# The expert chosen at the eighth pair of chunks goes first, with four of its tiles beside the last pairs of attention

**Profiler page.** The page is one execution under the profiler, slowest core; times in us unless marked ns, Lnnn a source line. Parts: engine busy times, 40 slices in busy tenths (PEclk is TensorE's granted clock), DMA queues, the critical chain, the costliest instruction groups (busy, mean ns, idle before and its releaser), DMA issues.

```text
span 1336.4 us, 26652 instructions
## 1 busy us (share of the span) xinstructions
PE 1239.8 (93%) x8897; PEld 1145.7 (86%) x8898; DVE 880.5 (66%) x1976; ACT 460.6 (34%) x975; POOL 443.0 (33%) x375
## 2 busy tenths in 40 slices
PE   4899999992999999999999999299999999999998
PEld 3787878772899999999999998299999999999997
DVE  6888888855778778778778778344444444444433
ACT  3555655642222222222222222332323323232321
POOL 8567787734614415060617600410101101010000
PEclk9999999996999999999999999699999999999999
DMA  8233433214413131313223320210101101010000
GB/s 304 67 102 125 136 119 110 69 49 153 181 69 136 47 135 41 141 54 122 94 91 109 127 109 21 80 36 19 36 21 34 54 1 54 18 35 18 0 19 18
DMA packets 36174, 105.44 MB, mean 79 GB/s; under 512 B 4992, under 2 KB 20352, under 8 KB 33664
## 3 DMA queue, kind: packets, MB, share of 16 engines
q1 hardware_dynamic: 26928, 55.62, 12.3%
q0 software_dynamic: 8592, 47.98, 10.2%
q10 hardware_dynamic: 576, 0.79, 0.2%
HBM read 77.83 MB, written 26.54 MB: 78 GB/s over the span
## 4 chain that ended last, share of the span: by engine, by line
PE 74%; DVE 8%; POOL 7%; issue 5%; ACT 4%; DMA 1%; another core or an unknown queue 0%; DVEq 0%; ACTq 0%; SPq 0%; POOLq 0%
PE pD L1529 13%; PE pD L1594 9%; PE pA L1594 9%; PE pS L1553 9%; PE pA L1553 8%; PE pA L1607 6%; PE pA L1343 5%; PE pA L1529 4%; PE pS L1607 3%; PE pA L1540 2%; PE pX L1509 1%; DVE W L974 1%; POOL fT L523 1%; POOL prods L558 1%; PE pD L1379 1%
## 5 line engine op out<-in xcount | busy, mean ns | idle before, releaser
L1204 DVE STREAM_TRANSPOSE pA<-pD 32x128 f32<-32x128 f32 x448 | 148.9, 332 | 54.1 <-PE pD L1529 47.9
L1284 DVE TENSOR_TENSOR gs<-pD,sig 128x384 f32<-128x384 f32 x96 | 53.5, 557 | 196.9 <-ACT sig L910 196.8
L1204 DVE STREAM_TRANSPOSE pA<-pA 32x128 f32<-32x128 f32 x432 | 143.6, 332 | 45.3 <-PE pA L1529 39.2
L692 POOL DMA_INDIRECT pair<-y_sorted,y_row x48 | 50.2, 1046 | 365.1 <-DVE z L1263 278.3
L858 ACT ACTIVATE hidH<-pA 128x512 fp32r<-128x512 f32 x110 | 66.0, 600 | 268.0 <-DVE pA L1204 263.2
L1343 PE MATMUL pA<-W 64*128 64x128 f32 x1920 | 141.8, 288 | 17.2 <-DVE W L974 11.5
L1529 PE MATMUL pD<-we,xsH 128*128 x498 | 155.5, 393 | 0.4 <-issue 0.4
L1343 PEld LDWEIGHTS pA<-W 64*128 64x128 f32 x1920 | 119.6, 191 | 36.5 <-DVE W L974 17.8
L1553 PE MATMUL pS<-we,hidH 128*128 x448 | 117.8, 344 | 2.4 <-DVE hidL L1211 2.0
L974 DVE TENSOR_TENSOR W<-W,prods 128x512 f32<-128x512 f32 (+1 forms) x120 | 97.8, 821 | 32.7 <-PE pA L1343 26.3
L910 ACT ACTIVATE sig<-pD 128x384 f32<-128x384 f32 x96 | 47.3, 492 | 208.4 <-PE pA L1594 208.2
(11 more groups left out here) (207 smaller groups left out, 2842.9 us busy)
## 6 DMA issues: line engine op xcount, KB each, us to landing
stage<-w POOLq DMA_DIRECT2D x14, 1536.0 KB, 8.8
qk<-qk_t SPq DMA_DIRECT2D x24, 512.0 KB, 3.7
xs<-x_sorted SPq DMA_DIRECT2D x55, 192.0 KB, 2.4
y_sorted<-yo SPq DMA_DIRECT2D x55, 192.0 KB, 1.9
fT<-f_t SPq DMA_DIRECT2D x12, 512.0 KB
vN<-v_n SPq DMA_DIRECT2D x24, 256.0 KB, 2.8
out<-fin SPq DMA_DIRECT2D x8, 576.0 KB, 2.8
stage<-w SPq DMA_DIRECT2D x2, 1536.0 KB, 13.7
```

Source lines behind the costliest of these rows:

```text
L692: pool.indirect_dma_start(out=pair[:, j, k], out_offset=None, in_=y_sorted[:, :], in_offset=bass.IndirectOffsetOnAxis(ap=y_row[:, t * TS + ...
L1204: ins = dve.transpose(by_32[1][32 * q:32 * (q + 1), :, i], by_32[0][32 * i:32 * (i + 1), :, q])
L1284: dve.tensor_tensor(gs[:], pD[:, f % 2 * 512:f % 2 * 512 + TT], sig[f % 2][:], ALU.mult).then_inc(s_u, 1)
```

**Old kernel.**

| what | value |
|---|---|
| time, median of 3 | 1334.63 us |
| the profiled execution: time, span | 1338.19 us, 1336.4 us |
| TensorE busy | 1239.8 us (93%) |
| VectorE busy | 880.5 us (66%) |
| ScalarE busy | 460.6 us (34%) |
| GpSimd busy | 443.0 us (33%) |
| mean granted TensorE clock | 0.978 |

**Task.**

```python
for t in range(S):                       # attention, per head
    state = f[:, :, t, :, None] * state + einsum('bhd,bhe->bhde', k[:, :, t], v[:, :, t])
    y[:, :, t] = einsum('bhd,bhde->bhe', q[:, :, t], state)
x = y.transpose(0, 2, 1, 3).reshape(3072, 384)

noisy = x @ w_gate + log1p(exp(x @ w_noise)) * noise
top2 = the two largest of each row of noisy; top2_w = softmax over the two
for e in range(8):
    rows whose first or second choice is e:
        out[rows] += top2_w * (relu(x[rows] @ w1[e]) @ w2[e])     # 384 -> 1024 -> 384

xn = out / sqrt(mean(out * out) + 1e-6) * rms_g
result = (silu(xn @ w_gate2) * (xn @ w_val2)) @ w_out2            # 384 -> 1536 -> 384
```

**Patch.** At the end of step 10 the pairs 0 to 7 have been counted. VectorE takes the expert with the most rows so far, and SyncE loads that expert's weights (instead of expert 0's at the start). The others keep their order behind it, so the table, the rows of the result and GpSimd's weight loads go through a permutation (`turn`). Since 8 pairs have 4096 of these rows, the expert with the most of them has at least 512, which is four full tiles: these four need no table, and their rows have been scattered. Steps 12 to 14 of the pipeline are written out by hand with the four tiles (`early`) between their parts. The early tiles use other banks: the hidden part lies in `pS` and `pA[1]`, both halves of it are transposed by TensorE (later tiles have the second half transposed by VectorE), and the output goes to `pA[1]`. There are 55 slots in all, as before. In step 11 the split of the first half of the weights stands among the pair's work. SyncE clears the rows behind all eight regions, where ScalarE did four of them.

```diff
+EARLY = 4
+FIRST_PAIR = 7
...
+        def early(t):
+            return t.i is None and t.c < EARLY
         def y_bank(t):
+            if early(t):
+                return pA[1][:, 0, 0:DM]
             return pS[:, 0:DM] if t.par == 0 else pA[1][:, 0, 0:DM]
         def hidden_bank(t, h):
+            if early(t):
+                return pA[1][:, 1] if h else pS[:]
             return pA[1][:, 1] if h and t.par else pD[:, h * HF:(h + 1) * HF]
...
-            for n in range(3):
+            for n in range(EARLY, EARLY + 3):
                 body(Tile(n))
-            with eng.Fori(0, (SLOTS - 7) // 4) as i:
-                for c in range(3, 7):
+            with eng.Fori(0, (SLOTS - EARLY - 7) // 4) as i:
+                for c in range(EARLY + 3, EARLY + 7):
                     body(Tile(c, i))
@@ SyncE
-            sp.dma_start(stage1[:], w1[0]).then_inc(s_stage, 16)
-            sp.dma_start(stage2[:], w2[0]).then_inc(s_stage, 16)
             pairs(body)
-            sp.wait_ge(s_tab, TAB_COUNT)
-            clear_rows(sp, range(0, E, 2))
+            sp.wait_ge(s_most, 3)
+            e = sp.value_load(first_i[0:1, 0:1], min_val=0, max_val=E - 1)
+            sp.dma_start(stage1[:], w1[bass.ds(e, 1)].rearrange("a p c -> (a p) c")).then_inc(s_stage, 16)
+            sp.dma_start(stage2[:], w2[bass.ds(e, 1)].rearrange("a p c -> (a p) c")).then_inc(s_stage, 16)
             for s in s_sc:
-                sp.wait_ge(s, 64 * (NP // 4))
+                sp.wait_ge(s, 64 * 2)
+            for n in range(EARLY):
+                load_early(Tile(n), e)
...
+            store_rows(Tile(0))
+            sp.wait_ge(s_tab, TAB_COUNT)
+            clear_rows(sp, range(E))
+            for s in s_sc:
+                sp.wait_ge(s, 64 * (NP // 4))
+            sp.wait_ge(s_zero, 16 * E)
+            sp.wait_ge(s_tab, TAB)
+            wait_alone(sp, s_tx, 1)
+            load_rows(Tile(4))
@@ ScalarE
+            def high_weights(k, h):
+                if k == 0 and h == 0:
+                    act.wait_ge(s_a[0], FILLS * (NP - 1) + 1)
+                    act.wait_ge(s_a[1], FILLS * (NP - 1) + 1)
+                    act.wait_ge(s_w, NT)
+                    act.wait_ge(s_prod, FILLS * NP)
+                    act.wait_ge(s_stage, 32)
+                c = slice((4 * k + h) * WE // 2, (4 * k + h + 1) * WE // 2)
+                act.copy(we[:, c], (stage1, stage2)[k][:, h * WE // 2:(h + 1) * WE // 2]).then_inc(s_split0, 1)
...
+                if k == NP - 1:
+                    high_weights(0, 0)
...
+                if k == NP - 1:
+                    high_weights(0, 1)
@@ VectorE, in body(k)
+                if s == FIRST_PAIR:
+                    count_so_far()
...
+                if s == FIRST_PAIR:
+                    choose_first()
+                if k == NP - 1:
+                    low_weights(0, 0)
...
+                if k == NP - 1:
+                    low_weights(0, 1)
@@ TensorE
             def turn_hidden(t):
                 pe.wait_ge(s_relu, t.times(1, 1))
...
+                if early(t):
+                    for k in range(FC // 2):
+                        c = slice(k * P, (k + 1) * P)
+                        ins = pe.transpose(pA[0][:, 1, c], hid[:, HF:][:, c], ident[:])
+                    ins.then_inc(s_ht, 1)
...
+            for k in range(NP):
+                body(k)
+            a, b = NT - 2, NT - 1
+            turn_keys(a)
+            ranks(NP - 3)
+            logits(NP - 2)
+            attend(a, (0,))
             turn_rows(Tile(0))
+            attend(a, (1, 2, 3))
+            key_values(a)
+            hidden(Tile(0))
+            pe.wait_ge(s_xl, 1)
+            turn_x(a)
+            attend(b, (0, 1, 2, 3))
+            turn_hidden(Tile(0))
+            turn_x(b)
+            logit_parts(NP - 1)
+            ranks(NP - 2)
             turn_rows(Tile(1))
-            hidden(Tile(0))
-            turn_hidden(Tile(0))
+            logits(NP - 1)
+            output(Tile(0))
+            ranks(NP - 1)
+            hidden(Tile(1))
+            pe.wait_ge(s_pl, PL * (NP - 1) + 1)
+            at = HT + 2 * P + 6 * E
+            pe.matmul(pD[:, at:at + E], ones[:], hits[:, :, 0], start=True, stop=True).then_inc(s_cnt, 1)
+            turn_rows(Tile(2))
+            turn_hidden(Tile(1))
+            hidden(Tile(2))
+            turn_rows(Tile(3))
+            turn_hidden(Tile(2))
+            output(Tile(1))
+            hidden(Tile(3))
+            turn_hidden(Tile(3))
+            output(Tile(2))
+            turn_rows(Tile(4))
+            output(Tile(3))
+            pe.wait_ge(s_tab, TAB)
+            hidden(Tile(4))
+            turn_rows(Tile(5))
+            turn_hidden(Tile(4))
             def slot(t):
```

More of the change, by code:

```diff
@@ L178, in program @@
         moved = sb("moved", [P, E])
+        rows_now = sb("rows_now", [P, E])
+        most = sb("most", [P, 8])
+        first_i = sb("first_i", [P, 8], U32)
+        first = sb("first", [P, 1])
+        not_first = sb("not_first", [P, E])
+        in_turn = sb("in_turn", [P, E])
+        turn_i = sb("turn_i", [1, E], I32)
+        turn = sb("turn", [P, E, E])
+        turned = sb("turned", [P, E, E])
+        turn_row = sb("turn_row", [P, E])
+        to_next = sb("to_next", [1, E])
+        count_t = sb("count_t", [P, E])
+        start_t = sb("start_t", [P, E])
+        start_e = sb("start_e", [P, E])
+        shifted = sb("shifted", [P, NT, 2])
         shift = sb("shift", [P, NT, 2])
@@ L239, in program @@
         row_now = [sb(f"row_now{i}", [P, 2, 2], U32) for i in range(4)]
-        assert where[0] <= nc.sbuf_usable_end, (where[0], nc.sbuf_usable_end)
+        pair_end = where[0]
+        assert pair_end <= nc.sbuf_usable_end, (where[0], nc.sbuf_usable_end)
         where[0] = we_odd_at + 4 * 4 * WE
@@ L245, in program @@
         gateL = sb("gateL", [P, KC * F2], F32R)
+        where[0] = max(where[0], (pair_end + 31) // 32 * 32)
         acts_at = where[0]
@@ L249, in program @@
         xsL = [sb(f"xsL{i}", [P, DM], F32R) for i in range(2)]
-        hid = sb("hid", [P, HF])
+        hid = sb("hid", [P, F])
         hidH = [sb(f"hidH{i}", [P, F], F32R) for i in range(2)]
@@ L339, in program @@
         s_zero = sem("s_zero")
+        s_most = sem("s_most")
+        s_turn = sem("s_turn")
         s_xs = [sem(f"s_xs{i}") for i in range(4)]
@@ L430, in program @@
         NEXT_Z = 8
-        TAB_COUNT, TAB = 1, 13
+        TAB_COUNT, TAB = 1, 16
         ZS, ZS_PAIR = 5, 2
@@ L493, in store_rows @@
                 sp.dma_start(y_sorted[bass.ds(t.times(P), P), :], yo[t.par][:]).then_inc(s_ys[t.par], 16)
-            for n in range(4):
-                load_rows(Tile(n))
             def slot(t):
@@ L502, in slot @@
                 store_rows(t)
-            slot(Tile(0))
+            store_rows(Tile(0))
[7 more added lines that the diff above has]
+            load_rows(Tile(4))
             with sp.Fori(0, (SLOTS - 7) // 4) as i:
@@ L625, in body @@
                     decay_state(2 * p)
-                if is_pair(r):
+                if is_pair(r) and r < NP - 1:
                     add_noise(r)
@@ L649, in _ @@
             split.n = 0
-            pool.wait_ge(s_tab, TAB)
-            for s in s_xs:
-                pool.wait_ge(s, 16)
+            pool.wait_ge(s_turn, 2)
             for e in range(1, E):
+                at = pool.value_load(turn_i[0:1, e:e + 1], min_val=0, max_val=E - 1)
                 if e > 1:
@@ L658, in _ @@
                 pool.wait_ge(s_we, 2 * e)
-                pool.dma_start(stage1[:], w1[e]).then_inc(s_stage1, 16)
-                pool.dma_start(stage2[:], w2[e]).then_inc(s_stage2, 16)
+                pool.dma_start(stage1[:], w1[bass.ds(at, 1)].rearrange("a p c -> (a p) c")).then_inc(s_stage1, 16)
+                pool.dma_start(stage2[:], w2[bass.ds(at, 1)].rearrange("a p c -> (a p) c")).then_inc(s_stage2, 16)
+                if e == 1:
+                    pool.wait_ge(s_y, NT)
+                    pool.wait_ge(s_yrow, 10)
+                    for s in s_sc:
+                        pool.wait_ge(s, 64 * (NP // 4))
                 part = [we[:, (e % 2 * 4 + k) * WE:(e % 2 * 4 + k + 1) * WE] for k in range(4)]
@@ L685, in _ @@
             pool.wait_ge(s_g2, SLOTS + 1)
-            pool.wait_ge(s_yrow, 4)
+            pool.wait_ge(s_yrow, 10)
             for t in range(NT2):
@@ L824, in body @@
                     take_x(b - 2)
[L825 to L840, removed]
             def high_x(t):
@@ L850, in rectify @@
                     act.wait_ge(s_th, t.times(1))
+                if 1 <= t.c <= EARLY:
+                    act.wait_ge(s_ht, min(t.times(1), EARLY))
                 act.wait_ge(s_g1, t.times(2, 1))
-                act.activation(hid[:], hidden_bank(t, 0), ACT.Relu).then_inc(s_relu, 1)
+                ins = act.activation(hid[:, 0:HF], hidden_bank(t, 0), ACT.Relu)
+                if early(t):
+                    act.wait_ge(s_g1, t.times(2, 2))
```

(274 more changed lines are left out.)

4 lines of the change are left out of this document (2 added, 2 removed).

**After the run.** New time over old: 0.9929, so faster.

| what | before | after |
|---|---|---|
| time, median of 5 runs | 1334.63 us | 1325.21 us (1323.24 to 1328.13) |
| ratio, 95% interval | | 0.9929 (0.9912 to 0.9945) |
| the profiled execution: time, span | 1338.19, 1336.4 us | 1325.68, 1324.0 us |
| TensorE busy | 1239.8 us (93%) | 1247.3 us (94%) |
| mean granted TensorE clock | 0.978 | 0.987 |

The kernel is 9.4 us faster, 0.7% and clear of its interval; the forecast was 15.1 us, with a range that holds the measured time.

A forecast was written before the change was run, and what follows sets the result against it. TensorE was taken to bound the kernel before and after the place of the change. Tile 4's output ending near 373 instead of 387.5 gains 14.5 us, taken as 15: 1319.5 us, range 1312 to 1328.

The forecast's parts named there:

- four tiles, 36.3 us, move into the hole: Between attention and the first expert tile, TensorE nearly still: four tiles of 9.08 us leave the steady stretch, 36.3 us.
- splitting the weights within the last pair delays attention by 4 us: Last attention pair: half of splitting the first expert's weights now stands there, estimated at 4 us of delay.
- the early tiles wait about 2 us each for Relu and low part, 8 in all: Four early expert tiles: they share one pair of banks, so each waits about 2 us, 8 in all.
- the 10 + 38 us given to them: TensorE after the last key transposes at 295.39: about 10 us of attention and routing, about 38 us for four tiles.
- the forecast 355.5: Start of tile 4 in the expert stage: 295.4 + 4 + 10 + 38 + 8 = 355.5 us.
- the like moment of the kernel before, 351.23: End of tile 0's output before; with 36.3 us added, tile 4's output must end before 387.5 to gain.
- the pipeline is filled once more, for some 17 us: At tile 4: of the 19.3 us from first matmul to output end some 2 go, so output ends near 373.
- table and scatters are ready in time: Before tile 4: table and late scatters, needed by 355, ended before 326 and are ready even if pushed by two tiles.
- the pause of the last pair for late weights could cost 20 us: Last pair: ScalarE waiting in order for late weights could cost 20 us; with slower interleaving, near 1340; slower had chance 0.05.
- everything behind the hole runs as before, at 9.08 us a tile: Expert stage: two tiles start 18.16 us apart, 9.08 us a tile back to back, the rate used for the forecast.

**Why the forecast of 15 us came out at 9.4.**

The main cause of the measured gain is the interleaving: four expert tiles of 9.08 us each run where TensorE stood idle behind attention. With that alone undone, the four tiles placed behind the table of slots, the kernel took 1343.31 us instead of 1325.21. The main cause of the shortfall is the placement of the tensors in SBUF: the kernel before with the changed kernel's placement, and nothing else changed, took 1341.6 us against 1334.0, 0.50% more (0.36 to 0.64%, or 4.8 to 8.5 us), with two expert tiles 18.28 us apart instead of 18.16. Measured at like placement, the new schedule gains 1341.6 - 1325.2 = 16.4 us (the two kernels ran in different sets, whose kernels before had 1334.0 and 1334.6); at a placement that keeps the old rates it gains 1334.0 - 1314.9 = 19.1 us.

- **That four tiles, 36.3 us, move into the hole.** Right. TensorE's busy time from 312 to 328 us went from 0.91 to 15.46 us, the granted clock from 0.50 to 1.00.
- **That splitting the weights within the last pair delays attention by 4 us.** About 1. The key transposes of the last chunks stood at 295.39 us in the kernel before, but its trace holds a stop of 3.63 us ahead of them that the other traces lack, so 291.8 without it; two more traces of the kernel before, with only the later activations moved, have 291.67 and 291.24. The changed kernel has 293.82 with a granted clock of 0.83 from 35 to 45 us, and 292.39 in the run with its activations 32 bytes further, where that clock was 1.00 as in the three of before: 0.6 to 1.2 us later at like clock. ScalarE did wait 4.1 us for the weights to land in that pair, but it had idle time there.
- **That the early tiles wait about 2 us each for Relu and low part, 8 in all.** Too much. TensorE waited 1.2 us for three Relus, 1.1 ahead of the first tile and 1.8 for tile 4's rows: 4.1 us. But what was left of attention and the four tiles took more than the 10 + 38 us given to them: from 293.82 to 349.28 are 55.5 us, 51.4 without these waits. The two errors cancel (55.5 against 56), so tile 4's start at 349.28 and not at the forecast 355.5 comes nearly all from the starting point: the stop of 3.63 us in it, and the delay priced too high. The stop does not change the forecast gain, as the like moment of the kernel before, 351.23, holds it too.
- **That the pipeline is filled once more, for some 17 us.** 349.28 to 368.03 is 18.75: VectorE makes tile 5's low part behind half of tile 4's transposes, TensorE stands still for 2.83 us, and the next 18 matmuls run partly at a low clock (6.02 us for 4.21).
- **That table and scatters are ready in time.** Nearly: TensorE waited 1.8 us for tile 4's rows. They waited for the clearing of rows behind the regions, whose last transfer took 10.62 us while the next expert's weights landed at 385 GB/s.
- **That the pause of the last pair for late weights could cost 20 us.** It did not happen; the first pair of weight loads was issued at 267.2 us, and the split began at 279.5.
- **The step that failed: that everything behind the hole runs as before, at 9.08 us a tile.** No term stood for it. The forecast took the steady rates from the trace of before, while the diff adds 1088 bytes of small tensors ahead of all weights and lifts the activations by 4000 to 6048 bytes. With that placement two tiles take 18.28 instead of 18.16 us and nine gate matmuls 1.59 instead of 1.56. In the traces this is 2.9 us in the experts and 2.7 in the dense layer. Run alone, that placement cost the kernel before 1341.6 - 1334.0 = 7.6 us by the medians, with a ratio of 1.005 (1.0036 to 1.0064), which is 6.7 us.

So the schedule terms, with errors both ways, gave 15 where 16.4 was measured at like placement, and the missing term of 6.7 to 7.6 us makes the rest. That the time came near the forecast is in part luck: errors of several us in the schedule terms cancelled, and what was left of them made up for 1.3 us of the missing term.

What stays open: which property of the placement matters. Moving only the activations of the kernel before by 32 bytes gave 18.26 us for two tiles and 1339.6 us in all; by 64 bytes, 18.43 and 1342.6. That rules out their start modulo 64 as the cause. The hidden and the output matmuls also react differently (4.19 and 4.17 us; 4.20 and 4.24). Whether it is a conflict between the two operands of a matmul or with another engine was not tried. Nor is it shown what decides where the clock drops for a moment. The last output of the experts took 4.45 us in some traces and 6.0 in others, with the clock of the moment, in kernels before and after alike, and the hidden part of tile 5 took 6.02 us in one trace and 4.37 and 4.44 in two.

**What to carry to other kernels.**

Price a filled hole by the moment at which the like piece of work ends, before and after, and not by the busy time moved: of 36.3 us moved 16 to 19 were gained. Then treat every new tensor as a change of all addresses behind it: compare the rate of an untouched inner group of matmuls before and after, and if it moved, allocate the new tensors at the end and keep the old addresses. Here that edit alone turned 1325.2 us into 1314.9; in the traces 5.5 of 9.1 us are the rates, and the other 3.6 stand at one tile that began earlier and kept its clock, which is not shown to come from the placement. And look at the granted clock of both traces at every hole before a difference of 2 us is put down to the change.

**What the runs showed of the hardware that was not expected.**

TensorE's matmul rate in this kernel depends on where in SBUF its operands lie. At a granted clock of 1.00 in both, nine gate matmuls took 1.56 or 1.59 us (173 or 177 ns each), 18 hidden ones 4.13, 4.19, 4.20 or 4.21, and 24 output ones 4.17, 4.19 or 4.24, with the same instructions. The Trainium skill (SBUF — State Buffer, Operand start alignment) tells that an operand must start at a multiple of its element size, and that this is about legality, not speed. All placements here are multiples of 32 bytes, which that rule allows, and the times of the kernel before still differ by up to 0.6% with them.
